# Counting the chosen experts with a stationary operand of 128 columns of ones

**Trace summary.** One profiled execution on the slowest core, in us unless ns is written; L12 is line 12 of the kernel. 1 busy time (PEld: TensorE's weight loads), 2 busy tenths in 40 slices (PEclk: granted clock), 3 DMA queues, 4 the chain that ended last, 5 costly groups with the idle time before them and its releaser, 6 DMA issues.

```text
span 1064.9 us, 27216 instructions
## 1 busy us (share of the span) xinstructions
PE 982.6 (92%) x6367; PEld 496.1 (47%) x6367; DVE 759.4 (71%) x2221; ACT 672.7 (63%) x1622; POOL 202.8 (19%) x437
## 2 busy tenths in 40 slices
PE   7677827999999999999999999999999999999886
PEld 5454312454444545445444454444444444444443
DVE  5675945677786777867778677786777867778554
ACT  5553723566666666666666666666666666666553
POOL 6870011111111111111111111111111111111100
PEclk9886958899999999999999999999999999999999
DMA  9995711001101011010110101101011010110000
GB/s 339 387 393 185 237 31 33 26 24 39 34 24 49 24 39 34 24 49 24 39 34 24 49 24 39 34 24 49 24 40 33 24 49 25 40 32 24 18 22 21
DMA packets 66552, 70.99 MB, mean 67 GB/s; under 512 B 33326, under 2 KB 55638, under 8 KB 65225
## 3 DMA queue, kind: packets, MB, share of 16 engines
q1 hardware_dynamic: 66505, 70.41, 21.3%
HBM read 40.81 MB, written 23.55 MB: 60 GB/s over the span
## 4 chain that ended last, share of the span: by engine, by line
PE 86%; DMA 5%; DVE 4%; issue 3%; ACT 2%; POOL 0%; SPq 0%; ACTq 0%; DVEq 0%; POOLq 0%
PE y L1295 45%; PE up L1318 23%; PE up L1308 7%; DMA GW<-in_x 3%; PE y L1372 2%; PE up L1234 1%; PE TB L1334 1%; PE TB L1358 1%; PE SM L1346 1%; DMA wraw<-in_moe_w 1%; PE SM L1366 1%; DVE GW L728 1%; PE up L1155 1%; DVE hlo L878 1%; DMA E4T<-E 1%
## 5 line engine op out<-in xcount | busy, mean ns | idle before, releaser
L878 DVE SCALAR_TENSOR_TENSOR hlo<-up,hhi 128x500 f16<-128x500 f32 x736 | 493.9, 672 | 170.7 <-ACT hhi L606 168.0
L606 ACT ACTIVATE hhi<-up 128x500 f16<-128x500 f32 x736 | 424.2, 583 | 170.3 <-PE up L1318 84.2
L1318 PE MATMUL up<-ytb,W1B 128*128 (+1 forms) x1104 | 276.1, 380 | 11.9 <-issue 11.6
L1295 PE MATMUL y<-hhi,W2A 128*128 128x500 f16 x736 | 218.2, 378 | 10.5 <-DVE hlo L878 5.5
L1295 PE MATMUL y<-hhi,GW 128*128 128x500 f16 x736 | 214.9, 373 | 0.4 <-DVE hlo L878 0.4
L1318 PEld LDWEIGHTS up<-ytb,W1B 128*128 x1104 | 108.6, 99 | 148.5 <-issue 39.7
L1308 PE MATMUL up<-E4T,GW 128*128 (+1 forms) x368 | 139.4, 382 | 0.0
L1295 PE MATMUL y<-hlo,W2A 128*128 128x500 f16 x368 | 138.8, 377 | 0.0
L1295 PE MATMUL y<-hlo,GW 128*128 128x500 f16 x368 | 137.4, 373 | 0.0
L1295 PEld LDWEIGHTS y<-hhi,W2A 128*128 x736 | 68.2, 98 | 93.1 <-issue 46.2
L516 POOL TENSOR_TENSOR st<-ss,root 125x4 f32<-125x4 f32 x46 | 46.8, 1018 | 250.8 <-ACT TB L632 250.8
(11 more groups left out here) (164 smaller groups left out, 1021.0 us busy)
## 6 DMA issues: line engine op xcount, KB each, us to landing
wraw<-in_moe_w SPq DMA_DIRECT2D x24, 512.0 KB, 5.0
xth<-x_turned SPq DMA_DIRECT2D x46, 250.0 KB, 2.8
out<-yout SPq DMA_DIRECT2D x46, 250.0 KB
GW<-in_x SPq DMA_DIRECT2D x10, 1024.0 KB, 10.2
x_turned<-GW SPq DMA_DIRECT2D x10, 1000.0 KB, 9.4
W1B<-in_moe_w SPq DMA_DIRECT2D x8, 512.0 KB, 11.5
x_turned<-GW SPq DMA_DIRECT2D x2, 750.0 KB, 7.0
GW<-in_x SPq DMA_DIRECT2D x1, 768.0 KB, 10.0
```

The costliest lines, as they stand in the source:

```text
L606: nc.scalar.activation(hhi[:, (u % UP) * CT:(u % UP + 1) * CT], ups[u % UP][:, 0:CT], ACT.Relu).then_inc(s["hi_done"], 1)
L878: nc.vector.scalar_tensor_tensor(hlo[:, o:o + CT], ups[u % UP][:, 0:CT], 0.0, hhi[:, o:o + CT], ALU.max, ALU.subtract).then_inc(s["lo_done ...
L1295: ins = mm(y[:, 0:CT], W[:, bass.ds(woff + (fb * 2 * C + o), C)], h[:, k * CT:(k + 1) * CT], start=opens and fb == 0 and n == 0, stop=fb = ...
L1318: ins = mm(ups[k][:, 0:CT], W1B[:, bass.ds(woff + (wl * F + fb * P), P)], ytb[:, bass.ds(yoff + yl * CW, CT)], start=n == 0, stop=n == 2)
```

**Starting point.**

- median of 3 runs: 1066.23 us (1062.35 to 1068.05)
- profiled execution, span: 1064.9 us
- TensorE matmul (PE) busy: 982.6 us, 92%
- TensorE weight load (PEld) busy: 496.1 us, 47%
- VectorE (DVE) busy: 759.4 us, 71%
- ScalarE (ACT) busy: 672.7 us, 63%
- counts, L1366: 192 loads and 192 matmuls

**Task.**

```python
def mab(q, kv):
    s = scale * (q @ kv.transpose(0, 2, 1))
    a = softmax(s)
    return a @ kv
h = mab(I, x)                      # x: (2, 11456, 128), I: (2, 32, 128)
x = mab(x, h).reshape(22912, 128)
# twice, with other router and weights:
expert_idx = np.argmax(logits, axis=1)
for e in range(8):
    mask = expert_idx == e
    if not mask.any():
        continue
    h = np.maximum(x[mask] @ w1[e], 0.0)          # 128 -> 1024
    out[mask] = gate_w[mask, None] * (h @ w2[e])  # 1024 -> 128
```

**Patch.** The tile of ones becomes 128 columns wide, and the matmuls of `counts` write their sums to all 128 partitions of the PSUM tile in place of partition 0 alone. The consumer still reads partition 0.

```diff
-        ones16 = sb("ones16", [P, 1], f16)
+        ones16 = sb("ones16", [P, P], f16)
...
-                        ins = mm(SM[0:1, 0:2 * NE], ones16[0:TQ, :], oneh[:, :, j, :], start=j == 0, stop=j == TJ - 1)
+                        ins = mm(SM[:, 0:2 * NE], ones16[0:TQ, :], oneh[:, :, j, :], start=j == 0, stop=j == TJ - 1)
```

**Estimate beforehand.** The prediction took TensorE, busy for 92% of the span, to bound the kernel where the change acts. Saving 0.17 us in some 44 of 48 steps gave 7.5 us, so 1059 us, range 1055.5 to 1066.

**After the run.** The kernel now needs 0.82% less time.

The changed kernel takes 1055.76 us (median of 6 runs, 1051.73 to 1061.68), the kernel before 1065.3 us (median of 6 runs in the same comparison, 1062.35 to 1068.05). The ratio is 0.9918, with a 95% interval of 0.99 to 0.9935: faster by 0.65 to 1.0%, or 8.7 us by the ratio. The profiled execution has a span of 1053.0 us, where that of before had 1064.9 us.

The account below looks back on a forecast made before the run.

Parts of the forecast that it names:

- TensorE sets the end, so the saving is kept: Main steps: TensorE idles only 10.5 us over the largest down-projection group's 736 matmuls, so nearly every microsecond saved is kept.
- A full-width small matmul costs 0.025 us: Counts: a full-width small matmul costs about 0.025 us with its load hidden, a narrow one 0.043 us.
- TensorE empties itself when the width of its operand changes: Around the counts: no weight load starts for 0.41 us before the narrow group, which costs another 0.10 us behind it.
- The saving of a step, 0.17 us: Counts in a main step: 4 x 0.025 = 0.10 us in place of 0.17 + 0.10 = 0.27 us.
- The strongest way to the other side: Counts' 128-column, 125-row loads stay unhidden, some 0.10 us each; step grows about 0.13 us, 1072 us; slower by over 0.5%: 0.05.
- the smaller gain: Down matmuls behind the counts: only the emptying behind the group goes, gaining 4.5 us; no chance of its own given.
- The longer fill of the wider tile lies off the path: Tile of ones: its longer fill, like the 128 written rows, lies off the path; no size given.
- The flags come earlier, and nothing waits for them: After the counts: flags come slightly earlier and nothing waits for them; no size given.
- The total: Whole kernel: 1059 us, range 1055.5 to 1066; faster by over 0.5% 0.66, within 0.5% 0.29, slower 0.05.

**Why the prediction was right.**

The main cause of the measured gain: with one column of ones, the four small matmuls of the counts made TensorE run empty twice in every step, once before them and once behind; with 128 columns they fit into the stream. A main step fell from 18.99 to 18.80 us, and since TensorE bounds these steps, the kernel kept it: the time went from 1065.3 to 1055.76 us, ratio 0.9918 (0.99 to 0.9935). That it is the change of width and not the narrow matmuls as such was shown by a kernel that used 128, 1, 128 and 1 columns in turn: half the narrow matmuls and twice the changes gave a step of 19.17 us, longer than the 18.99 us of four narrow ones. "Run empty" stands for what the rows show: the first narrow load started 0.30 us behind the start of the up matmul before it, and that of 128 columns starts together with it.

- **TensorE sets the end, so the saving is kept.** Right. In 41 full steps the saving is 41 x 0.19 = 7.7 us, and the group of down matmuls had 10.2 us of idle time in the whole kernel, as before (10.5 us). The ratio gives 8.7 us, and its bounds 6.9 to 10.7 us; seven more groups of counts lie outside these steps, where other waits hide what they give.
- **A full-width small matmul costs 0.025 us**, read beforehand from twelve score matmuls at 0.29 us. Right: four took 0.09 us in the chain.
- **TensorE empties itself when the width of its operand changes.** Right, and sharper than it was put: it is not every change of width. With 96 columns no gap opened (the step was 18.87 us), with 32 and 64 the gap before the group was 0.42 and 0.41 us, as with one. The Trainium skill has this on the page "TensorEngine Tiling (Array Packing)", section "Tiling Modes", Key Properties: a change of tiling mode, and not of the tile alone, drains TensorE; its modes have 32, 64 or 128 columns. If the mode goes with the operand's width, which the page doesn't say, these widths would part between 64 and 96, and the traces agree.
- **The saving of a step, 0.17 us** (0.27 us for the narrow group and what it costs behind it, less 0.10 us). It was 0.19 us, and the forecast was right to charge the change of width for all of it: narrow matmuls among themselves are no dearer than wide ones, since four more in the same group added 0.10 to 0.11 us, and a load of one column takes 81 ns against 97 ns for 128. The missing 0.02 us come from the reading: the pieces of the chain are rounded (0.92 us by their starts and not 0.17 + 0.74), and an undisturbed group of down matmuls takes 0.63 us and not 0.64 us.
- **Full width is a second condition that the forecast didn't know.** With 96 columns, where nothing runs empty, the group took 0.15 us and not 0.09 us, and a load 125 ns and not 97 ns; so 0.07 us of the 0.19 us a step would have been missed by an operand that is wide, but not full. The Trainium skill says on the page "TensorE: Matmul & The Clock Gate", section "Weight-path perf modes — Fast Weight Load (FWL) and DoubleRow", that the fast load asks for 128 weights and an input that is not fp32; the 125 against 97 ns of these fp16 operands agree with it.
- **The strongest way to the other side**, a load of 128 columns with 125 rows that stays unhidden and makes the kernel slower (1072 us), did not happen: the loads started 0.21 us before their first matmul, under the up matmul, and took 97 ns each, as those of 128 rows do. Nor did the smaller gain, in which only the emptying behind the group goes (put at 4.5 us; 44 x 0.10 us are 4.4 us): the counts fell by 0.08 us and the down matmuls behind them by 0.09 us.
- **The longer fill of the wider tile lies off the path.** Right, and no effect of its place in memory shows either: with the wide tile and one column of it used, the kernel took 1065.72 us, ratio 1.0013 (0.9996 to 1.0029).
- **The flags come earlier, and nothing waits for them.** Nothing waited in the kernels before and after (0.00 to 0.01 us before the next step's up matmuls in nearly all full steps). In three kernels whose counts took longer (0.22 to 0.33 us), a wait for issue of typically 0.03 to 0.08 us stood there. Whether that is the flags, no run shows.
- **The total.** The forecast was 1059 us; 44 x 0.17 = 7.5 us were taken from a median of 1066.23 us. The saving of a step was a little larger, and the median of before in the comparison was 1065.3 us, 0.9 us lower. Both go the same way, and the range of 1055.5 to 1066 us held the time by 0.3 us only.

**What to carry to other kernels.**

Where a small matmul stands between full-width ones in a stream that TensorE bounds, give it a stationary operand that fills the 128 columns, even if only one row of the result is read: here each trip to 64 or fewer columns and back cost 0.17 to 0.19 us (up to 0.23 us with 64), as much as 7 full-width small matmuls of 0.025 us, and it depended on the number of trips and not on the number of matmuls made on them. Wide is not enough: 96 columns kept 0.12 us of the 0.19 us. If narrow operands can't be avoided, put them together. The sign in a trace is a weight load that starts 0.30 us behind the start of the matmul before it, in place of together with it.

**What was not expected.**

- The dependence on the width is not even. From 1 to 64 columns the step grew (18.99, 19.01, 19.07 us), then fell to 18.87 us with 96 and 18.80 us with 128: by the step, widening the operand to 64 columns was worse than leaving it at one. In the time of the whole kernel this can't be told (ratio 1.0015, 0.9996 to 1.0034).
- A load of 96 columns was longer than one of 128 (median 125 against 97 ns).
- Four more pairs of load and matmul in the step cost more outside their place than in it: 0.11 us at the group, but 15 us in all (1079.71 against 1064.65 us), of which 785.71 - 778.64 = 7.1 us in the full steps. A wait for issue of 0.05 to 0.11 us opened in each of them before the next step's up matmuls. More instructions are not needed for it: with 64 columns it was 0.04 us, and with 128 and 1 columns in turn 0.03 us. Its cause is open.
- Twelve up matmuls that take 2.70 us at 2.4 GHz took 4.39 us where the granted clock was 0.61 on average, that is, mostly at 1.2 GHz. In the profiles of all eight kernels such a slow group (3.95 to 5.18 us) stands behind a wait for issue of 2.5 to 4.3 us (once of 1.08 us) in one to three of the steps at the end, and not always in the same ones: two in the kernel before, one in the kernel after, three in that with the narrow group twice. So the profiled spans of these kernels differ by some microseconds that the rows don't tie to the width, and the length of a full step is the better measure of an edit to the counts. In the last step of the kernel with the narrow group twice the wait was 4.09 us against 0.92 us before. This kernel has one instruction packet more (25 against 24); that its waits at the end come from it was only argued.
